# Attention output in token order with the router's logits as extra columns, and a new order in the first expert tile, on one core

## The chip, the cores and the metric

The kernel runs on one core of a Trainium2 chip. Its time is device microseconds of one execution; the figure is the median of three runs. A profiled execution gives the trace that is read here. The engines are TensorE (PE, with PEld for the loads of its stationary operand), VectorE (DVE), ScalarE (ACT), GpSimd (POOL) and SyncE (SP), which issues most of the DMAs.

## The reference, cut to what matters

A gated linear attention (4 batches, 8 heads, 768 tokens, head size 48) feeds a mixture of 8 experts (top 1, width 1024) and then a gated MLP with RMS norm (width 1536).

```python
for t in range(S):                                    # attention
    state = f[:, :, t, :, None] * state + np.einsum('bhd,bhe->bhde', k[:, :, t], v[:, :, t])
    y[:, :, t] = np.einsum('bhd,bhde->bhe', q[:, :, t], state)
...
logits = x @ w_gate + modality_bias[modality_id]      # experts, x is y with the heads side by side
e_idx = np.argmax(logits, axis=1)
out[mask] = gate_w[mask, None] * (np.maximum(x[mask] @ w1[e], 0.0) @ w2[e])
...
g = xn @ w_gate; val = xn @ w_val                     # MLP
return (silu * val @ w_out).astype(np.float32)
```

## The kernel before, in words

**Attention.** The work is cut into 24 tiles: 6 chunks of 128 tokens (`c`) times 4 batches (`b`), each with all 8 heads as 4 pairs (`PR`). A pair's two heads lie at partitions 0 to 47 and 64 to 111. Every engine runs the same list of steps (`steps`), one for each tile, and in one step it handles stages of several tiles: `tile(c, b, back)` is the tile `back` steps ago. TensorE, in one step: transposes k of the tile one back (`ks_ps`, L739), its scores k by q (`sc_ps`, L747), then for the tile three back x and the logits (L770), and for the tile two back `growth` (L704, what the chunk adds to the state) and `read`: the state read (L720) and the values (L727), which sum y transposed, channels by tokens, in `yT_ps`. ScalarE copies `yT_ps` to `yT` (L565), and L770 multiplies `yT` by `turn_gate`, an identity beside the router's weights: 96 columns of x in token order and 8 of logits for each pair of heads. ScalarE copies x out (L552), VectorE sums the logits over the pairs (L631). VectorE also makes kT and qT from q, k and factors (L601, L602), runs the scan of the decays (L589), masks the scores (L610) and adds growth to the state (L618, two operations, one for each head of the pairs). For each chunk it then picks the experts (`choose`), TensorE counts (`count`, L118 and L119), VectorE turns the counts to rows (`place`), and GpSimd scatters the rows of x into a region of DRAM for each expert (L138). SyncE loads q, k and the decay's logits of a tile (`load_qkf`, two DMAs of 288 KB) and v (`load_v`, 192 KB), the first once the buffer's tile four back is done, the second two tiles later.

**Ahead.** After the fourth chunk the kernel picks the expert with most tokens so far and loads its weights (`load_weights`) and first rows, so that the first expert tile can start when the attention ends. Every fp32 operand of the expert stage is split into a high part (cast, ScalarE, `hi_...`) and a low part (difference, VectorE, `lo_...`), and three matmuls take the place of one.

**Experts.** `tiles` runs a tile "first", then a loop of "middle" tiles, then "last", each of 256 tokens. On TensorE a tile is `hidden(0)`, `hidden(1)`, `gather_y(0)`, `hidden(2)`, `gather_y(1)`, `hidden(3)`, `gather_y(2)`, `gather_y(3)` with the transposes of the next tile's x before one of the last (`turn_x`, L1779). In the first tile VectorE also places the last chunk's tokens, makes the table that tells SyncE which expert and which rows the next tiles take (`table_of_tiles`), the rows of the tiles (`rows_of_tiles`), and for each token its row of y (`rows_of_tokens`, L1627 to L1639) and its gate (`gates_of_tokens`, L1643). SyncE loads the next expert's weights and x once the table is there. GpSimd makes the low parts of the MLP's weights in six thirds (L1410), which arrive through a three-slot buffer (`load_third`), and after each scatters four tiles' token rows. Order comes from each engine's program order and semaphores.

Of the kernel before, what the change touches and what calls it, by code (L numbers as in the profile page):

```python
# [23 lines left out]
XG = 2 * D + E  # L24
# [221 lines left out]
def attention(nc, qkf, v, w_gate, modality, bias, ident, rt, first, w1, w2, decay, flag, x_regions):  # L246
# [9 lines left out]
    with ExitStack() as ctx:  # L256
# [11 lines left out]
        v_in = sb("v_in", [P, B, DM])  # L268
# [16 lines left out]
        state = sb("state", [P, B, PR, P])  # L285
        grown = sb("grown", [P, B, PR, P])
        fade = sb("fade", [P, B, PR])
        yT = sb("yT", [P, 2, PR, P])
        turn_gate = sb("turn_gate", [P, PR, XG])
# [3 lines left out]
        ks_ps = ps("ks_ps", [P, PR, P])  # L293
        sc_ps = ps("sc_ps", [P, 2, 2, PR, P])
        yT_ps = ps("yT_ps", [P, PR, P])
        ds_ps = ps("ds_ps", [P, 512])
        x_ps = ps("x_ps", [P, 512])

        def x_pairs(n):
            bank = yT_ps[:].rearrange("p j t -> p (j t)") if n == NT - 1 else x_ps  # L300
            return bank[:, 0:PR * XG].rearrange("p (j r) -> p j r", j=PR)

        rt_ps = x_ps[:, PR * XG:PR * XG + 2 * E].rearrange("p (i e) -> p i e", i=2)
        flag_ps = ds_ps[:, DM:DM + 1]
# [24 lines left out]
        yT_zero = sem("yT_zero")  # L329
        yT_kept = sem("yT_kept")  # L330
        x_copied = sem("x_copied")
        x_kept = sem("x_kept")
        x_done = sem("x_done")
# [13 lines left out]
        def steps(step):  # L347

            for c in range(CH):
                for b in range(B):  # L350
                    step(c, b, c % 2)
            for b in range(B):
                step(CH, b, 0)
# [22 lines left out]
        CONSTS = 7  # L376
# [27 lines left out]
        def _(sp):  # L404
# [7 lines left out]
            def load_v(c, b, n):  # L412

                wait_past(sp, y_done, n - 3)
                sp.dma_start(v_in[:, b], v[n]).then_inc(v_landed[b], 16)
# [16 lines left out]
            sp.wait_ge(consts, CONSTS)  # L432
            for par in range(2):
                sp.dma_start(turn_gate[par * PAD:par * PAD + D, :, 2 * D:XG], w_gate[par]).then_inc(wg_in, 16)
# [17 lines left out]
        def _(pool):  # L452
# [8 lines left out]
                                    pattern=[[1, P]], channel_multiplier=-1).then_inc(consts, 1)  # L461
            set_pads(nc.gpsimd, 3)
            nc.gpsimd.memset(turn_gate[:, :, 2 * D:XG], 0.0).then_inc(consts, 1)
# [3 lines left out]
            pool.wait_ge(consts, 4)  # L467
            nc.gpsimd.tensor_copy(turn_gate[:, :, 0:2 * D].rearrange("p j (r d) -> p j r d", r=2),
                                  ident[:].rearrange("p (o r t) -> p o r t", o=1, r=2)[:, :, :, 0:D].broadcast_to([P, PR, 2, D])
                                  ).then_inc(consts, 1)  # L470
# [13 lines left out]
            def step(c, b, half):  # L484
                if not (at(c, 0) or at(c, 1)):


                    pool.wait_ge(marks, (c - 1) * Routing.PLACED)
                    if not at(c, CH):

                        pool.wait_ge(x_kept, (c - 1) * B + b + 1)
                    pool.sem_inc(ordered, 1)
                    rt.scatter(nc, half, b, x_regions).then_inc(ended if at(c, CH) else scattered[b], 16)

            steps(step)
# [5 lines left out]
        def _(act):  # L501
# [12 lines left out]
            def step(c, b, half):  # L514
# [11 lines left out]
                if (t := tile(c, b, 1)) and t[2] < GROWN:  # L526
                    _, s, n = t
                    act.wait_ge(k_turned, n + 1)
                    wait_past(act, ds_done, n - 3)
                    nc.scalar.copy(ks[:, s, :, 0:ROWS], ks_ps[:, :, 0:ROWS]).then_inc(ks_done, 1)  # L530
                if (t := tile(c, b, 3)) and t[2] < GROWN:
# [4 lines left out]
                    for j in range(PR):  # L536
                        last = nc.scalar.activation(state[:, s, j], grown[:, s, j], ACT.Copy,
                                                    scale=fade[:, s, j:j + 1])
                    last.then_inc(state_done, 1)
                if at(c, CH) and b == 1:  # L540
                    first.hi_x(nc, act, xT_ps, ahead_sems)
                    kept(tile(c, b, 2), ks_ps)
                    first.hi_w1(nc, act, 3, ahead_sems)
                if t := tile(c, b, 3):
                    _, s, n = t
                    act.wait_ge(x_done, n + 1)
                    slot = half if b == B - 1 else 1 - half
                    if not (at(t[0], 0) or at(t[0], 1)):

                        act.wait_ge(scattered[s], (t[0] - 1) * 16)  # L550

                    nc.scalar.copy(rt.x[:, slot, s, :].rearrange("p (j r) -> p j r", j=PR),  # L552
                                   x_pairs(n)[:, :, 0:2 * D]).then_inc(x_copied, 1)
                if at(c, CH) and b == 0:
                    for g in range(2):
                        first.hi_w1(nc, act, g, ahead_sems)
                if (t := tile(c, b, 2)) and not (at(c, CH) and b == 1):
                    kept(t, yT_ps)
# [1396 lines left out]
```

## Time and profile before

| what | value |
|---|---|
| median of 3 runs | 860.41 us (859.09 to 861.08) |
| profiled execution, its own time | 857.94 us |
| its span | 856.2 us |
| TensorE busy | 821.0 us (96%) |
| VectorE busy | 471.3 us (55%) |
| ScalarE busy | 385.9 us (45%) |
| GpSimd busy | 127.4 us (15%) |

The shares are means over stages: the attention ends at about 150 us, the experts at about 400, and the MLP takes the rest. What the change touches lies in the first 200 us, so rows from there are read stretch by stretch. Times in rows are microseconds from the span's start.

### The profile page before, as it was taken

The page shows a single profiled execution, that of the slowest core. Times are in us where ns is not written, and L with a number is a line of the kernel's source. Part 1 is how long each engine was busy: PE and PEld are TensorE (multiplying, and loading weights), DVE is VectorE, ACT ScalarE, POOL GpSimd, SP SyncE. Part 2 cuts the span into 40 slices and gives each one's busy share as a digit, 9 for nine tenths or more (in the row PEclk, how much of TensorE's full clock was granted, in tenths as well). Part 3 has the DMA queues.
Part 4 walks back from the last instruction along what each step waited for, and adds up shares of the span by engine and source line. Part 5 has one row for each costly group of instructions (what it writes and reads, how often), then busy time and mean ns, then how long its engine had stood idle before and what let it go on. Part 6 is the DMA issues. An engine that isn't in the chain of part 4 may idle for free.

```text
span 856.2 us, 15107 instructions
## 1 busy us (share of the span) xinstructions
PE 821.0 (96%) x5300; PEld 750.8 (88%) x5300; DVE 471.3 (55%) x782; ACT 385.9 (45%) x742; POOL 127.4 (15%) x143
## 2 busy tenths in 40 slices
PE   6899997789999999989999999999999999999997
PEld 6788886779999999989888888888888888888887
DVE  8999997778767666643544343343334334333332
ACT  5888886455665555553323312331231223123112
POOL 3012113248444000010000200100020010001001
PEclk9999999999999999999999999999999999999999
DMA  9877756698987787732000100200020000000000
GB/s 190 175 157 181 169 133 240 224 364 251 306 257 244 263 319 268 243 98 71 22 1 14 61 1 1 73 0 0 0 73 0 0 37 0 0 0 37 0 0 37
DMA packets 44086, 96.54 MB, mean 113 GB/s; under 512 B 9168, under 2 KB 25040, under 8 KB 43920
## 3 DMA queue, kind: packets, MB, share of 16 engines
q1 hardware_dynamic: 39952, 85.81, 34.2%
q0 software_dynamic: 3840, 9.47, 3.1%
q10 hardware_dynamic: 256, 0.79, 0.3%
q8 instruction: 21, 0.34, 0.2%
q14 instruction: 17, 0.14, 0.1%
HBM read 76.75 MB, written 19.29 MB: 112 GB/s over the span
## 4 chain that ended last, share of the span: by engine, by line
PE 78%; issue 2%; DVE 1%; DMA 1%; SPq 0%; POOL 0%; ACT 0%; DVEq 0%; ACTq 0%
PE h_ps L1771 16%; PE h_ps L1773 16%; PE h_ps L1772 16%; PE ym_ps L1771 7%; PE ym_ps L1773 7%; PE ym_ps L1772 7%; PE xTm_ps L1772 3%; PE xTm_ps L1771 3%; PE xTm_ps L1773 3%; PE xT_ps L1788 1%; PE xTm_ps L1779 1%; DMA w_in<-in_w 1%; POOL out L1434 0%; ACT w_hi L1452 0%; SPq L1292 0%
## 5 line engine op out<-in xcount | busy, mean ns | idle before, releaser
L1746 DVE TENSOR_TENSOR gs<-h_ps,sig 128x512 f32<-128x512 f32 x72 | 49.8, 691 | 176.2 <-ACT sig L1546 176.2
L1546 ACT ACTIVATE sig<-h_ps 128x512 f32<-128x512 f32 x72 | 43.1, 598 | 159.5 <-PE h_ps L1773 159.5
L1557 ACT CAST h_hi<-hid 128x512 fp32r<-128x512 f32 x72 | 44.6, 620 | 149.6 <-DVE hid L1749 149.6
L1771 PE MATMUL h_ps<-x_hi,w_hi 128*128 128x256 f32 x312 | 89.3, 286 | 7.2 <-DVEq L1673 3.8
L1773 PE MATMUL h_ps<-x_lo,w_hi 128*128 128x256 f32 x312 | 89.2, 286 | 0.0
L1772 PE MATMUL h_ps<-x_hi,w_lo 128*128 128x256 f32 x312 | 89.0, 285 | 0.0
L1771 PE MATMUL h_ps<-w_hi,wg_hi 128*128 128x512 f32 x216 | 85.5, 396 | 0.0
L1773 PE MATMUL h_ps<-w_lo,wg_hi 128*128 128x512 f32 x216 | 84.6, 392 | 0.0
L1773 PE MATMUL h_ps<-w_lo,wv_hi 128*128 128x512 f32 x216 | 84.2, 390 | 0.0
L1771 PE MATMUL h_ps<-w_hi,wv_hi 128*128 128x512 f32 x216 | 84.0, 389 | 0.0
L1772 PE MATMUL h_ps<-w_hi,wv_lo 128*128 128x512 f32 x216 | 84.0, 389 | 0.0
L1772 PE MATMUL h_ps<-w_hi,wg_lo 128*128 128x512 f32 x216 | 83.9, 388 | 0.0
L1749 DVE TENSOR_TENSOR hid<-h_ps,gs 128x512 f32<-128x512 f32 x72 | 49.8, 692 | 56.9 <-PE h_ps L1773 56.9
L1771 PE MATMUL ym_ps<-w_hi,h_hi 128*128 128x384 f32 x208 | 72.4, 348 | 6.8 <-DVE h_lo L1683 3.3
L1655 DVE TENSOR_TENSOR w_lo<-w_in,w_hi 128x768 fp32r<-128x768 f32 x52 | 55.1, 1061 | 35.4 <-ACT w_hi L1452 35.2
L1759 DVE TENSOR_TENSOR h_lo<-hid,h_hi 128x512 fp32r<-128x512 f32 x72 | 49.8, 692 | 44.7 <-ACT h_hi L1557 44.7
L1773 PE MATMUL ym_ps<-w_lo,h_hi 128*128 128x384 f32 x208 | 70.6, 339 | 0.0
L1772 PE MATMUL ym_ps<-w_hi,h_lo 128*128 128x384 f32 x208 | 70.4, 339 | 0.0
L1771 PEld LDWEIGHTS h_ps<-x_hi,w_hi 128*128 128x128 f32 x312 | 60.4, 194 | 8.0 <-issue 4.1
L1773 PEld LDWEIGHTS h_ps<-x_lo,w_hi 128*128 128x128 f32 x312 | 60.3, 193 | 0.0
L1772 PEld LDWEIGHTS h_ps<-x_hi,w_lo 128*128 128x128 f32 x312 | 60.3, 193 | 0.0
L1683 DVE SCALAR_TENSOR_TENSOR h_lo<-h_ps,h_hi 128x512 fp32r<-128x512 f32 x52 | 35.9, 690 | 40.5 <-ACT h_hi L1475 40.5
(231 smaller groups left out, 1831.1 us busy)
## 6 DMA issues: line engine op xcount, KB each, us to landing
w_raw<-in_w SPq DMA_DIRECT2D x52, 384.0 KB, 5.1
w_in<-in_w SPq DMA_DIRECT2D x52, 384.0 KB, 5.4
qkf_in<-in_qkf SPq DMA_DIRECT2D x43, 288.0 KB, 5.0
y_sorted<-x_group SPq DMA_DIRECT2D x13, 384.0 KB, 3.4
v_in<-in_v SPq DMA_DIRECT2D x24, 192.0 KB, 4.6
x_regions<-zero_row SPq DMA_DIRECT2D x12, 384.0 KB, 3.4
x_group<-x_regions SPq DMA_DIRECT2D x12, 384.0 KB, 3.9
g_in<-in_wg SPq DMA_DIRECT2D x3, 768.0 KB, 7.7
```

The source lines that it names most:

```text
L1546: nc.scalar.activation(sig[:], g_ps, ACT.Sigmoid).then_inc(sig_done, 1)
L1557: nc.scalar.copy(h2_hi[:, fb % HELD], hid[:]).then_inc(h2_hi_done, 1)
L1655: nc.vector.tensor_tensor(w2_lo[:, 2 * g:2 * g + 2].rearrange("p b d -> p (b d)"), w2_in[:, g], w2_hi[:, 2 * g:2 * g + 2].rearrange("p b d ...
L1683: nc.vector.scalar_tensor_tensor(h_lo[:, g % 2], h_ps[:, g % 2], 0.0, h_hi[:, g % 2].bitcast(F32), ALU.max, ALU.subtract).then_inc(h_split, 1)
L1746: nc.vector.tensor_tensor(gs[:], g_ps, sig[:], ALU.mult).then_inc(gs_done, 1)
L1749: nc.vector.tensor_tensor(hid[:], v_ps, gs[:], ALU.mult).then_inc(hid_done, 1)
L1759: nc.vector.tensor_tensor(h2_lo[:, fb % HELD], hid[:], h2_hi[:, fb % HELD].bitcast(F32), ALU.subtract).then_inc(h2_split, 1)
L1771: nc.tensor.matmul(out, hi, rhs_hi, start=first, stop=False)
L1772: nc.tensor.matmul(out, lo, rhs_hi, start=False, stop=False)
L1773: return nc.tensor.matmul(out, hi, rhs_lo, start=False, stop=last)
L1779: mm = nc.tensor.transpose(xT_ps[:, k, s * P:(s + 1) * P], x_in[:, s, k * P:(k + 1) * P], ident[:])
L1788: mm = nc.tensor.transpose(xT2_ps[:, k % 2, q * P:(q + 1) * P], y_in[par][:, q, k * P:(k + 1) * P], ident[:])
```

## The change

Attention: v is loaded twice, in token order with 8 empty columns behind each head's 48 (`v_in`, `VG` = 56 columns a head) and transposed (`vT_in`, 192 KB). TensorE first multiplies `vT_in` by the router's weights (`gate_pair`), ScalarE copies the result into the 8 columns, and from there on logits are carried as further columns of v, of the growth and of the state. The scores and qT are now the stationary operands, and y comes out in token order with its logits (`x_heads`, two banks); yT, its copy and L770 are gone, and so are two clears at the start. The read moves one step later relative to k's transposes, but there is one stage fewer (`step_order` has 26 steps in place of 28). `choose` and `place` stand at other steps: the count, the placing and the scatters of a chunk come within the next chunk. The gates, vT and v of the first tile are loaded ahead of the third and fourth tile's q, k and f. At the end, the casts of w1 of the first expert stand in other steps.

First expert tile: all casts of w2 first; the count after half of `hidden(0)`; the first part of the table (`tiles_of_experts`) before the first low part of h; the load of x for the second tile after its first w1 load in place of the fourth; the casts of the first two thirds earlier; `rows_of_tiles` at the tile's end; `rows_of_tokens` on GpSimd, before its other work.

```diff
-        v_in = sb("v_in", [P, B, DM])
+        v_in = sb("v_in", [P, B, H, VG])
+        vT_in = sb("vT_in", [2 * D, B, PR, P])
...
+                sp.dma_start(vT_in[:, b].rearrange("p j t -> p (j t)"), vT[n]).then_inc(v_landed[b], 16)
+                sp.dma_start(v_in[:, b].rearrange("p h d -> p (h d)"), v[n]).then_inc(v_landed[b], 16)
...
+            sp.wait_ge(consts, GATES)
+            for par in range(2):
+                sp.dma_start(gate_pair[par * D:(par + 1) * D, :, par * E:(par + 1) * E], w_gate[par]).then_inc(wg_in, 16)
+            load_v(0, 0, 0)
             second_load(sp, 0)
-            load_v(0, 0, 0)
...
-                if (t := tile(c, b, 1)) and t[2] < GROWN:
+                if t := tile(c, b, 1):
                     _, s, n = t
                     act.wait_ge(k_turned, n + 1)
-                    wait_past(act, ds_done, n - 3)
-                    nc.scalar.copy(ks[:, s, :, 0:ROWS], ks_ps[:, :, 0:ROWS]).then_inc(ks_done, 1)
+                    if n < GROWN:
+                        wait_past(act, ds_done, n - 3)
+                        nc.scalar.copy(ks[:, s, :, 0:ROWS], ks_ps)
+                    nc.scalar.copy(v_in[:, s, :, D:VG], vg_ps.rearrange("p (h e) -> p h e", h=H)).then_inc(ks_done, 1)
...
-                    for r, d in ((0, 0), (PAD, D)):
-                        ds = ds_ps[:, 0:DM].rearrange("p (j e) -> p j e", j=PR)
-                        last = nc.vector.tensor_tensor(grown[r:r + D, s, :, r:r + D], ds[r:r + D, :, d:d + D],
-                                                       state[r:r + D, s, :, r:r + D], ALU.add)
-                    last.then_inc(grown_done, 1)
...
+                    nc.vector.tensor_tensor(grown[0:ROWS, s], ds_ps[0:ROWS], state[0:ROWS, s], ALU.add).then_inc(grown_done, 1)
...
+                    nc.vector.tensor_reduce(rt.logits[:, n, :], x_heads[:, :, :, D:VG].rearrange("p r j e -> p e r j"),
+                                            AX.XY, ALU.add).then_inc(x_kept, 1)
...
-            nc.vector.memset(grown[:], 0.0).then_inc(filled, 1)
-            nc.vector.memset(yT_ps[:], 0.0).then_inc(yT_zero, 1)
-            dve.wait_ge(filled, 4)
+            dve.wait_ge(filled, 3)
...
                 wait_past(pe, grown_done, n)
                 for j in range(PR):
-                    mm = nc.tensor.matmul(ds_ps[0:ROWS, 2 * D * j:2 * D * (j + 1)], ks[:, s, j, 0:ROWS],
-                                          v_in[:, s, 2 * D * j:2 * D * (j + 1)], start=True, stop=True)
+                    for par in range(2):
+                        r, end = (0, PAD) if par == 0 else (PAD, ROWS)
+                        mm = nc.tensor.matmul(ds_ps[r:end, j], ks[:, s, j, r:end], v_in[:, s, 2 * j + par],
+                                              start=True, stop=True)
                 mm.then_inc(ds_done, 1)
 
-            def read(c, b, t, acc):
-                cc, s, n = t
+            def read(cc, s, n):
+                if n < GROWN:
+                    growth(s, n)
+
+                wait_past(pe, x_kept, n)
+                if cc > 0:
+                    wait_past(pe, state_done, n - 3)
+                    for j in range(PR):
+                        for par in range(2):
+                            r = PAD * par
+                            nc.tensor.matmul(x_heads[:, par, j], qT[r:r + D, s, j], state[r:r + D, s, j], start=(j == 0), stop=False,
+                                             skip_group_check=True)
                 pe.wait_ge(masked, n + 1)
-                if at(c, 0):
-                    pe.wait_ge(consts, CONSTS)
-                pe.wait_ge(v_landed[s], (cc + 1) * 16)
-                if n < GROWN and n > 0:
-                    growth(s, n)
-
-                wait_past(pe, state_done, n - 3)
-                if not at(cc, 0):
-                    for j in range(PR):
-                        nc.tensor.matmul(acc[0:ROWS, j], state[0:ROWS, s, j, 0:ROWS], qT[0:ROWS, s, j], start=(j == 0), stop=False,
-                                         skip_group_check=True)
-                if at(cc, 0):
-                    pe.wait_ge(yT_zero, 1)
                 for j in range(PR):
                     for par in range(2):
-                        h, r = 2 * j + par, PAD * par
-                        mm = nc.tensor.matmul(acc[r:r + D, j], v_in[:, s, D * h:D * (h + 1)],
-                                              scores[:, s % 2, par, j], start=at(cc, 0), stop=(at(cc, 0) or j == PR - 1),
-                                              skip_group_check=True)
+                        mm = nc.tensor.matmul(x_heads[:, par, j], scores[:, s % 2, par, j], v_in[:, s, 2 * j + par],
+                                              start=(cc == 0 and j == 0), stop=True, skip_group_check=True)
                 mm.then_inc(y_done, 1)
...
+                    if n == 0:
+                        pe.wait_ge(wg_in, 32)
+                    pe.wait_ge(v_landed[s], (cc + 1) * 32)
+                    wait_past(pe, ks_done, n)
+                    for j in range(PR):
+                        mm = nc.tensor.matmul(vg_ps[:, 2 * E * j:2 * E * (j + 1)], vT_in[:, s, j], gate_pair[:, j], start=True, stop=True)
+                    if n < GROWN:
+                        pe.wait_ge(scaled, n + 1)
+                        for j in range(PR):
...
-                    for j in range(PR):
-                        mm = nc.tensor.matmul(x_pairs(n)[:, j], yT[0:ROWS, s % 2, j], turn_gate[0:ROWS, j],
-                                              start=True, stop=True)
...
+                        if g == 1:
+                            sp.wait_ge(scattered, 16 * B)
+                            load_x(1)
...
-            hi_w2(0, 0)
+            for g in range(GR):
+                hi_w2(0, g)
...
-                    hi_w2(0, 2)
-                    act.wait_ge(shifted, 1)
-                    nc.scalar.activation(prob, biased, ACT.Exp).then_inc(exp_ready, 1)
-                    nc.scalar.preload_act_table_set("sigmoid_and_others")
-                    hi_w2(0, 3)
+                    for i in range(EARLY):
+                        hi_third(i)
...
-                    rows_of_tokens()
+                    rows_of_tiles()
...
+                        if place == "first" and g == 0 and i == 1:
+                            pe.wait_ge(marks, Routing.CHOSEN)
+                            rt.count(nc, pre_ps, cnt_ps).then_inc(counted, 1)
...
+            def rows_of_tokens():
+                steps = [0]
+
+                def step(ins):
+                    ins.then_inc(pos_ready, 1)
+                    steps[0] += 1
...
+                def over_experts(a, half):
+                    while half:
+                        step(nc.gpsimd.tensor_tensor(a[:, :, 0:half], a[:, :, 0:half], a[:, :, half:2 * half], ALU.add))
+                        half //= 2
+
+                pool.wait_ge(rows_ready, 1)
+                moved, up = rt.chosen_all, moved_up[:].rearrange("p (o e) -> p o e", o=1)
+                nc.gpsimd.tensor_tensor(moved_up[:], first.one[:], tokens_before[:], ALU.mult).then_inc(pos_ready, 1)
+                nc.gpsimd.tensor_scalar(first_row[:], first.expert_f[:], float(REGION), None, ALU.mult).then_inc(pos_ready, 1)
+                nc.gpsimd.tensor_scalar(first_end[:], first.expert_f[:], float(REGION), float(TM), ALU.mult, ALU.add).then_inc(pos_ready, 1)
+                steps[0] = 3
+                step(nc.gpsimd.tensor_tensor(moved[:], rt.chosen_all[:], per_expert(to_y[:]), ALU.mult))
+                over_experts(moved[:], E // 2)
+                over_experts(up, E // 2)
+                step(nc.gpsimd.tensor_scalar(in_first[:], rt.row_all[:], first_row[:, 0:1], None, ALU.is_ge))
+                step(nc.gpsimd.tensor_scalar(pos_f[:], rt.row_all[:], first_end[:, 0:1], None, ALU.is_lt))
+                step(nc.gpsimd.tensor_tensor(in_first[:], in_first[:], pos_f[:], ALU.mult))
+                step(nc.gpsimd.tensor_tensor(in_first[:], in_first[:], per_token(moved_up[:, 0:1]), ALU.mult))
+                step(nc.gpsimd.tensor_tensor(pos_f[:], moved[:, :, 0], rt.row_all[:], ALU.add))
+                step(nc.gpsimd.tensor_tensor(pos_f[:], pos_f[:], in_first[:], ALU.subtract))
+                step(nc.gpsimd.tensor_scalar(pos[:], pos_f[:].rearrange("p c b -> p (c b)"), float(TM - 1), None, ALU.add))
```

## Rows read from the trace of the kernel before

**Rows 1.** Busy us of each engine by stretch (windows): clock, DMA share, GB/s last.
```profile
20.00:40.00 20.00, 16.09 (x184) 13.99 (x184) 19.15 (x35) 16.92 (x45) 0.00 (x0) 1.00 0.88 180
...
100.00:120.00 20.00, 19.59 (x219) 17.69 (x219) 18.98 (x44) 18.11 (x49) 4.62 (x4) 1.00 0.81 175
...
200.00:220.00 20.00, 20.00 (x146) 19.98 (x145) 14.93 (x15) 13.36 (x20) 11.62 (x9) 1.00 0.87 272
```

**Rows 2.** TensorE in order of time, one attention step: start, us, line, out<-in.
```profile
82.39 0.60 PE L739 MATMUL ks_ps<-ident,kT 112*128 112x112 f32 x4
82.93 1.16 PE L747 MATMUL sc_ps<-qT,kT 48*128 48x128 f32 x16
84.02 1.14 PE L770 MATMUL x_ps<-turn_gate,yT 112*128 112x104 f32 x8
84.99 0.94 PE L704 MATMUL ds_ps<-v_in,ks 128*112 128x96 f32 x8
85.77 1.05 PE L720 MATMUL yT_ps<-qT,state 112*112 112x128 f32 x8
86.76 1.08 PE L727 MATMUL yT_ps<-scores,v_in 128*48 128x128 f32 x16
87.77 0.60 PE L739 MATMUL ks_ps<-ident,kT 112*128 112x112 f32 x4
```

**Rows 3.** TensorE in order of time, the count of one chunk.
```profile
95.24 0.36 PE L118 MATMUL x_ps<-upto,before 128*128 128x8 f32 x2 [0.41 <-issue]
95.46 0.37 PE L119 MATMUL x_ps<-upto,ones_r 128*128 128x8 f32 x2
95.68 1.12 PE L770 MATMUL x_ps<-turn_gate,yT 112*128 112x104 f32 x8
```

**Rows 4.** TensorE in order of time: tile 0, tile 4, tile 20.
```profile
13.65 0.60 PE L739 MATMUL ks_ps<-ident,kT 112*128 112x112 f32 x4 [2.24 <-DVE qT L602]
...
31.30 0.57 PE L739 MATMUL ks_ps<-ident,kT 112*128 112x112 f32 x4 [0.78 <-ACT ks L530]
...
121.80 1.16 PE L747 MATMUL sc_ps<-qT,kT 48*128 48x128 f32 x16
```

**Rows 5.** Groups by line, 0 to 190 us: busy us, mean ns of one.
```profile
L589 DVE TENSOR_TENSOR_SCAN run<-neg_log,cap 128x516 f32<-128x516 f32 x24 | 29.4, 1227 | 1.4 <-ACT neg_log L512 1.3
L610 DVE TENSOR_TENSOR scores<-sc_ps,tri 128x1024 f32<-128x1024 f32 x24 | 28.8, 1201 | 0.2 <-PE sc_ps L747 0.2
...
L618 DVE TENSOR_TENSOR grown<-ds_ps,state 48x192 f32<-48x192 f32 x40 | 14.0, 350 | 0.3
...
L552 ACT COPY x_group<-x_ps 128x384 f32<-128x384 f32 x23 | 10.6, 462 | 2.6 <-PE x_ps L770 2.6
```

**Rows 6.** The start: first load of v, its landing, a clear on VectorE.
```profile
4.51 0.42 SPq L415 DMA_DIRECT2D v_in<-in_v  x1
...
DMA to landing us min/median/max: 8.6/8.6/8.6
...
7.46 1.76 DVE L682 MEMSET grown<- 128x2048 f32 x1 [0.37 <-issue]
```

**Rows 7.** The attention's last logits and the first expert matmul, by time.
```profile
149.33 0.19 DVE L631 TENSOR_REDUCE logits<-yT_ps 128x8 f32<-128x32 f32 x1 [0.70 <-ACT x_group L552]
...
152.54 0.36 PE L1771 MATMUL h_ps<-x_hi,w_hi 128*128 128x256 f32 x1 [3.76 <-DVEq L1673]
```

**Rows 8.** TensorE's waits in the first two expert tiles, by time.
```profile
169.90 0.44 PE L1771 MATMUL ym_ps<-w_hi,h_hi 128*128 128x384 f32 x1 [1.83 <-DVE h_lo L1683]
...
183.68 0.66 PE L1771 MATMUL ym_ps<-w_hi,h_hi 128*128 128x384 f32 x1 [2.98 <-issue]
```

**Rows 9.** The chain that ended last: start, us, what.
```profile
167.23 5.99 DMA w_in<-in_w
```

**Rows 10.** VectorE at the end of the first expert tile, by time.
```profile
178.70 0.16 DVE L1627 SCALAR_TENSOR_TENSOR moved_up<-one_expert,tokens_before 128x8 f32<-128x8 f32 x1
...
181.26 0.34 DVE L1643 TENSOR_REDUCE total<-scratch 128x24 f32<-128x192 f32 x1
```

More of the change, by code:

```diff
@@ L482, in _ @@
                                     pattern=[[1, P]], channel_multiplier=-1).then_inc(rt_made, 1)
[L484 to L495, printed above, removed]
+            for g in range(CH - 1):
+                pool.wait_ge(marks, (g + 1) * Routing.PLACED)
+                pool.sem_inc(ordered, 1)
+                for b in range(B):
+                    if g < CH - 2:
+                        pool.wait_ge(x_kept, (g + 1) * B + b + 1)
+                        pool.sem_inc(ordered, 1)
+                    rt.scatter(nc, g % 2, b, x_regions).then_inc(ended if g == CH - 2 else scattered[b], 16)
             for b in range(B):
@@ L541, in step @@
                     first.hi_x(nc, act, xT_ps, ahead_sems)
[L542 to L553, printed above, removed]
@@ L567, in _ @@
+                if at(c, CH - 1) and b == B - 1:
+                    first.hi_w1(nc, act, 0, ahead_sems)
+                if at(c, CH):
+                    for g in (1,) if b == 0 else (2, 3):
+                        first.hi_w1(nc, act, g, ahead_sems)
             nc.scalar.preload_act_table_set("natural_log_exp_and_others")
@@ L573, in _ @@
                 neg_logs(0, b, b)
-            steps(step)
+            for c, b in step_order():
+                step(c, b)
         @block.vector
@@ L773, in step @@
-                if (t := tile(c, b, 2)) and not (at(c, CH) and b == 1):
-                    read(c, b, t, yT_ps)
-                if at(c, CH) and b == 0:
-                    first.turn(nc, pe, xT_ps, ident, ahead_sems)
-            steps(step)
+            for c, b in step_order():
+                step(c, b)
 def general_attention(nc, qkf, v, w_gate, ident, rt, first, w1, w2, x_rows, flag, x_regions):
@@ L1531, in body @@
                 next_w2(3)
-                if place == "first":
-                    hi_third(1)
                 if place == "middle":
@@ L1692, in next_w2 @@
                         lo_w2(j + 1, g)
+                if place == "first":
+                    tiles_of_experts()
                 lo_h(0)
@@ L1706, in body @@
                     lo_w2(0, 2)
-                    lo_w2(0, 3)
-                    rows_of_tiles()
-                else:
+                if place == "last":
+                    dve.wait_ge(norm_in, 16)
+                    apply(0, 0)
+                if place == "middle":
                     next_w1(1)
@@ L1816, in body @@
                 hidden(0)
-                if place == "first":
-                    pe.wait_ge(marks, Routing.CHOSEN)
-                    rt.count(nc, pre_ps, cnt_ps).then_inc(counted, 1)
                 hidden(1)
```

252 lines of the change are left out of this document (106 added, 146 removed).

## The prediction

> **What bounds the kernel now.** I read the busy time by stretch first. In the attention (13.65 to 149.5 us) TensorE is busy 19.59 of 20 us and VectorE 18.98 [rows 1]; ScalarE is at 18.11, so all three are nearly full, and the DMA engines are too (0.81 to 0.88 of their time, for 175 to 180 GB/s). From 200 us on TensorE is busy 20.00 of 20, and the change leaves that work alone. So the question is what the change does to TensorE's work per attention tile, to the two ends of the attention, and to the first two expert tiles.
>
> Next, TensorE's order of time for one tile. One step runs from the transposes at 82.39 to the next at 87.77: 5.38 us, without a gap [rows 2]. Its parts, start to start: transposes of k 0.54, scores 1.09, x and logits from yT (L770) 0.97, growth (L704) 0.78, state read (L720) 0.99, values (L727) 1.01. The matmuls are fp32, each recorded as two passes. Per pass this is 0.12 for L770 (128 stationary columns, 104 moving), 0.098 for growth (112 and 96), and 0.063 and 0.068 for values and scores, which use half of the array each, two at a time.
>
> What does a pass cost when almost nothing moves? The routing count shows it: four passes with a 128x128 stationary and 8 moving columns go from 95.24 to 95.68, 0.110 each [rows 3]. Eight moving columns cost as much as 104, so what is paid for is the load of 128 columns. The Trainium skill (TensorE: Matmul & The Clock Gate, LDWEIGHTS) gives a load as its columns over 1.2, 107 ns for 128; by that rule the trace agrees, and the terms below would come out some 3% lower.
>
> From the transposes of tile 4 (31.30) to the scores of tile 20 (121.80) are 90.5 us [rows 4], 16 tiles: 5.66 a tile, with the counts and short waits in it.
>
> **The change, part by part: TensorE's step.** Values and logits now leave in token order: the scores (128x128) are the stationary operand and 56 columns of v and gate move.
> - Removed: L770, 0.97, and L727, 1.01. Added for them: 8 matmuls, 16 passes on the whole array with 128 stationary columns: 16 x 0.110 = 1.76, and 0.1 for leaving the half-array mode (L720 takes 0.99 for 8 passes that should take 0.89, before such a change): 1.86. This is the heart of the forecast. Half-array pairing is lost and the moving operand's shortness buys nothing.
> - Added: v times gate, 4 matmuls with 128 stationary columns and 16 moving, 8 x 0.110 = 0.88.
> - Growth: 8 matmuls in place of 4, in column halves. Not in the trace in this form; nearest is L727 (same halves, 48 stationary columns), 1.01 for 16 passes. Below, 0.75, if a pass took 0.098 x 56/112 = 0.049. I take 0.95.
> - State read: 8 matmuls in row halves, 128 stationary columns. Nearest is L747 (same shape of stationary, row halves), 1.09. Below, 0.85, as 56 columns move and not 128. I take 1.09, since the loads are the same.
> - Transposes 0.45 (they follow a whole-array part now), scores 1.09.
> Sum: 0.88 + 0.45 + 1.09 + 0.95 + 1.09 + 1.86 = 6.32 against 5.38. Bounds 5.85 and 6.6 (with L770's 0.12 for each whole-array pass).
>
> The other engines get shorter. VectorE: two adds of 0.35 [rows 5] become one over 224 columns, about 0.38; it saves some 0.35 a tile, from 5.37 (18.98/20 of 5.66) to about 5.0. ScalarE loses the copy of yT and gains a smaller one. Neither is the bound, so their saving is worth nothing while TensorE needs 6.3. But VectorE now waits each step for the copy of x, which waits for the values. Behind that wait stand clamp, kT, qT, scan and mask, and the factors of ScalarE that kT needs: copy 0.46, scan 1.23, mask 1.20 for 1,024 columns [rows 5], kT and qT as much again for 2 x 512, factors an estimated 1.3 for their 1,032 columns, and 0.3 for logits: an estimated 5.7 us after the values. The mask is first needed by the values of the next step, 6.3 later: the wait costs nothing, and would from a chain of over 6.3 on (the choice of experts, once in four steps, comes near it).
>
> The 90.5 us [rows 4] become: 16 x 6.32 = 101.1, five counts of 0.44 = 2.2, less 1.1 for the state read that tile 3 hasn't: 102.2. **+11.7 us** (+4 to +16).
>
> **Start and first chunk.** A clear of 1.76 at 7.46 [rows 6] and a smaller one leave VectorE, which would put factors and kT some 2 earlier than now (first transposes 13.65 [rows 4]). But TensorE's first work is now v times gate, which waits for v and vT of tile 0. Today v of tile 0 is issued at 4.51 and takes 8.6: it lands at 13.1 [rows 6]. In the new order the two gate loads, vT and v go on SP's queue ahead of tile 2's and tile 3's q, k and f, which land later; what is ahead of v is about the same number of bytes. So the start is about where it was, at 13 to 13.5. The gain of VectorE is lost on this wait. Each tile now loads 576 + 224 + 192 = 992 KB in place of 768, and needs them a step earlier. Up to v of tile 4 that is some 6.3 MB; at the 180 to 190 GB/s of this stretch it lands at 35 to 37; TensorE alone would come there at about 33 (2.7 for the first step, 5.2 to 5.3 for the next three). I take 34.5 against 31.30: **+3.2** (0 to +5).
>
> **End of the attention.** From the scores of tile 20 to the last logits 27.7 us pass (121.80 to 149.52 [rows 4, 7]). After: growth, state and values of tile 19 3.9 and scores 1.1; tiles 21 and 22 4.9 each (no growth, no transposes), count 0.44; tile 23 2.0, transposes of x 0.7, the read of 22 3.0, the read of 23 3.0; copy, and then on VectorE lo of the third w1 group, 2.3 behind. 26.1: **-1.6** (-4 to +1). One step fewer pays for the dearer ones. From the last logits to the first expert matmul 3.0 pass [rows 7]; that stays.
>
> **First expert tile.** w2's casts all come first; that ends the wait of 1.83 before the third gather_y (169.90 [rows 8]), and the count half a group earlier brings the table about 1 us forward. But the second tile starts when w2's first group has landed and been split: the load of 5.99 us from 167.23 [rows 9] is its releaser. It is still issued behind four w1 loads and now a load of x too, so I take 0.9. Then TensorE sits 2.98 us until 183.68 [rows 8], because VectorE does rows_of_tokens (from 178.70) and the gates (from 181.26 [rows 10]) before that tile's first h_lo. The wait goes by about 1: 2.56 us of rows_of_tokens leave, 1.2 of rows_of_tiles come. On GpSimd, behind the last scatters, they are seventeen small dependent operations; at two to three times VectorE's 2.56 for eleven they take some 6 to 7 us, and what is queued there (the first wg_lo, then the scatters of token rows) starts about 4 later. The load of the fourth third waits for that wg_lo on SP's queue, and the third tile's padding and weights stand behind it: also 3 to 4 later, with an estimated 10 us of slack. If that slack weren't there, the second tile's end would give 3 back. **-1.5** (-5 to +1).
>
> **Sum.** 11.7 + 3.2 - 1.6 - 1.5 = +11.8 us on the profiled execution's 857.94 (span 856.2 and 1.7 around it): 869.7. The median of the runs is 2.5 above that execution, so the same sum gives 872 there; I say 871.
>
> **Rivals.**
> - *Passes go at the half-array pace (faster).* If the 24 new whole-array passes cost 0.063 like L727's, values are 1.01 and v times gate 0.5, the step is 5.1, and VectorE's 5.0 with its waits bounds at 5.2. Place: every step; it decides once a whole-array pass costs under 0.08. Then 16 x (5.2 - 5.66) = -7.4, chunk 0 +1, end -4, experts -1.5: about -12, 848.5. For it: these passes move 56 columns. Against it: the count's 0.110 with 8 columns [rows 3]. 0.09.
> - *All unknown prices at their lower bound.* Step 5.85, chunk 0 not held by loads, clock and waits of the second expert tile mended: +4 + 0 - 3 - 4, about -2 to +1: 859. 0.11.
> - *DMA bounds.* 992 KB in and 192 KB scattered are 1.21 MB a tile. At 175 to 180 GB/s that is 6.7 to 6.9 us, above TensorE's 6.43; at 0.81 to 0.88 of busy time these rates aren't yet the limit, which would be 205 to 216, 5.6 to 5.9. If it is, +5 to +7 more: 877. 0.10.
> - *TensorE's loads bound, as summed.* 863 to 876. 0.70.
>
> Range: 859 to 880. Faster by over 0.2% (1.7 us, about what a measurement of this kernel can tell from no change) 0.14 (the first rival and half of the second), within 0.05, slower 0.81.
>
> **What the profile after would show.** A step of TensorE of 6.3 us in the middle, values 1.86 for 16 passes of 128 stationary columns, v times gate 0.88; TensorE still at 19 of 20 or more, VectorE and ScalarE with idle time before the logits and the copy of x; scores of tile 20 near 137. First TensorE work waiting for v or the gates at 13; the end of the first expert tile without a wait before the third gather_y. Wrong if whole-array passes come closer than 0.1 us, or if waits of VectorE or DMA stand between them.

## The result, and the profile after

The changed kernel takes 982.9 us (median of 4 runs, 980.65 to 987.1) where the kernel before took 859.75 on the same chip (4 runs, 858.43 to 861.08): ratio 1.1438, 95% interval [1.1395, 1.1481]. The forecast was 871.0, its range 859 to 880. The sign is right and the size is far off: 123 us in place of 11. Of the runs below, one of e3 (980.39) and one of e9 (921.3) took over 1.5% longer than their fellows; the medians given count them, the ratios don't.

The page of the profiled execution (span 978.9 us; 24.5 us to a slice) shows where to look:
```profile
PE   6999999999988999999989999999999999999998
...
PEclk8555555555578999999999999999999999999999
```
TensorE's granted clock, in tenths of full speed, falls in the first slice and stands at half until 281 us; later it is at the lower level only for some us about 300. The windows, with the granted clock in the third column from the end:
```profile
20.00:40.00 20.00, 20.00 (x130) 18.51 (x132) 9.40 (x19) 6.97 (x22) 0.00 (x0) 0.50 0.82 176
100.00:120.00 20.00, 20.00 (x144) 18.55 (x144) 10.29 (x22) 8.67 (x26) 0.96 (x1) 0.50 0.43 112
200.00:220.00 20.00, 20.00 (x144) 18.66 (x143) 10.57 (x29) 8.67 (x26) 2.41 (x2) 0.50 0.35 92
260.00:280.00 20.00, 14.64 (x75) 14.23 (x76) 8.32 (x29) 6.19 (x9) 1.73 (x8) 0.50 0.24 80
280.00:300.00 20.00, 16.38 (x110) 16.03 (x109) 13.73 (x32) 12.22 (x16) 3.59 (x4) 0.93 0.79 280
```
Before, the same stretches had 1.00, and from 100 to 120 us VectorE was busy 18.98 of 20 and ScalarE 18.11 [rows 1]. Now TensorE is busy 20.00 of 20 at 0.50, which is 1.2 GHz and not 2.4, and VectorE has half of its time free. TensorE alone sets the pace, at the lower clock. One step, TensorE in order of time:
```profile
90.91 0.99 PE L715 MATMUL turn_ps<-ident,kT 112*128 112x112 f32 x4
91.83 2.08 PE L722 MATMUL sc_ps<-qT,kT 48*128 48x128 f32 x16
93.84 1.10 PE L680 MATMUL ds_ps<-v_in,ks 128*64 128x56 f32 x16
94.87 1.96 PE L694 MATMUL x_ps<-state,qT 48*128 48x56 f32 x16
96.76 3.66 PE L699 MATMUL x_ps<-v_in,scores 128*128 128x56 f32 x16
100.22 1.85 PE L711 MATMUL turn_ps<-gate_pair,vT_in 96*128 96x16 f32 x8
101.90 0.99 PE L715 MATMUL turn_ps<-ident,kT 112*128 112x112 f32 x4
```
From transposes to transposes 10.99 us, against 5.38 before [rows 2]. The scores, which the change doesn't touch, take 2.01 start to start and took 1.09. The values take 3.46 for 16 passes, 0.216 each.

Where the 122.7 us of span (978.9 less 856.2) lie, by the landmarks of [rows 4, 7]: transposes of tile 4 at 47.90 against 31.30, **+16.6**; from there to the scores of tile 20, at 225.71, 177.8 against 90.5, **+87.3**; from there to the last logits (270.78) 45.1 against 27.5, **+17.5**; first expert matmul at 275.05, 4.3 behind, against 3.2, **+1.1**; from it to the end 703.9 against 703.7. All of it is in the attention, and nothing in the experts.

How it begins:
```profile
12.60 1.04 PE L711 MATMUL turn_ps<-gate_pair,vT_in 96*128 96x16 f32 x8 [1.89 <-DMA v_in<-in_v]
13.48 0.58 PE L715 MATMUL turn_ps<-ident,kT 112*128 112x112 f32 x4
13.99 1.38 PE L722 MATMUL sc_ps<-qT,kT 48*128 48x128 f32 x16
18.87 1.89 PE L711 MATMUL turn_ps<-gate_pair,vT_in 96*128 96x16 f32 x8 [3.50 <-DMA v_in<-in_v]
```
```profile
14.00:15.00 1.00, 1.00 (x17) 1.00 (x16) 0.58 (x2) 0.12 (x1) 0.00 (x0) 0.90 0.96 188
15.00:16.00 1.00, 0.37 (x4) 0.08 (x2) 1.00 (x2) 0.97 (x2) 0.00 (x0) 0.50 0.98 167
```
TensorE's first real work starts 1.05 us earlier than before, after 1.89 us of waiting for v, as forecast. Then it stands 3.50 us for v and vT of tile 1. The clock fell ahead of that second wait, while tile 0's scores ran: 0.90 from 14 to 15 us, 0.50 behind. A v-times-gate group of eight passes takes 1.04 ahead of the fall and 1.89 behind it.

Two theories follow. *Gap*: the waits at the start made the clock fall, and that is all. *Step*: the new step doesn't hold the full clock. The first is mended by a few matmuls that fill the waits, the second isn't. The kernel before waits 2.24 us at the same place, ahead of 13.65 [rows 4], and its profiled execution has 1.00 all through the attention.

### The profile page after: what moved, and what is told of

Its sections match the earlier page's. It is cut to its first block, busy times and chain, and to the rows that moved or that the text cites. A ratio compares the mean times of both kernels' runs of the same rounds, so it can differ in the third digit from the quotient of the medians.

```text
span 978.9 us, 15783 instructions
## 1 busy us (share of the span) xinstructions
PE 952.0 (97%) x5620; PEld 880.8 (90%) x5620; DVE 457.1 (47%) x749; ACT 371.9 (38%) x742; POOL 129.2 (13%) x159
## 4 chain that ended last, share of the span: by engine, by line
PE 67%; DMA 2%; SPq 1%; issue 1%; DVE 1%; POOL 0%; ACT 0%; ACTq 0%; DVEq 0%
PE h_ps L1755 14%; PE h_ps L1754 14%; PE h_ps L1756 14%; PE ym_ps L1754 6%; PE ym_ps L1756 6%; PE ym_ps L1755 6%; PE xTm_ps L1754 3%; PE xTm_ps L1756 3%; PE xTm_ps L1755 3%; PE xT_ps L1771 1%; PE xTm_ps L1762 1%; DMA x_group<-x_regions 1%; DMA w_in<-in_w 1%; POOL out L1436 0%; DMA x_regions<-zero_row 0%
## 5 line engine op out<-in xcount | busy, mean ns | idle before, releaser
L699 PE MATMUL x_ps<-v_in,scores 128*128 128x56 f32 x384 | 87.9, 423 | 0.0
L699 PEld LDWEIGHTS x_ps<-v_in,scores 128*128 128x128 f32 x384 | 83.7, 330 | 2.5
L537 ACT COPY x_group<-x_ps 128x384 f32<-128x384 f32 x24 | 11.5, 479 | 151.6 <-PE x_ps L699 151.6
```

The source lines that it names most:

```text
L537: nc.scalar.copy(rt.x[:, cc % 2, s, :].rearrange("p (j r d) -> p r j d", j=PR, r=2), x_heads[:, :, :, 0:D]).then_inc(x_copied, 1)
L699: mm = nc.tensor.matmul(x_heads[:, par, j], scores[:, s % 2, par, j], v_in[:, s, 2 * j + par], start=(cc == 0 and j == 0), stop=True, skip ...
```

## The experiments

**e1 and e2: one half of the change each.** e1 has the attention of before and the new first expert tile; e2 the new attention and the expert tile of before.

> The attention of the kernel before with the new first expert tile. Both theories of the loss (the new attention step, the gap at its start) lie in the attention, so this run should be near the time of before: 857 to 860 by the sum of the prediction (-1.5 us), granted clock 1.00 through the attention. If the new order of the experts were what lowers the clock or costs the time, it would be above 870.

> The new attention with the expert stage of before. Theory 'attention': all of the loss is here, 980 to 985 us, granted clock 0.50 from about 15 to 280 us. Rival 'experts': near 860.

Measured: e1 861.13 us, ratio 1.0004 [0.9991, 1.0017]. e2 982.83, ratio 1.1414 [1.1393, 1.1435]. The attention costs everything.

Some traces of the old attention with the new experts bear on the gap theory too. Windows of e8 (described below), whose attention is that of before:
```profile
16.00:18.00 2.00, 2.00 (x15) 1.77 (x14) 1.81 (x3) 1.35 (x4) 0.00 (x0) 0.50 1.02 199
22.00:24.00 2.00, 2.00 (x25) 1.74 (x24) 1.40 (x5) 2.00 (x6) 0.00 (x0) 1.00 1.09 209
```
There TensorE waited 3.62 us ahead of 13.73, the clock was at 0.50 from 14 to 20 us, and it came back. So a fall at the start isn't peculiar to the new attention; that the clock then stays down is.

The experts' half wins nothing, though two of TensorE's waits did shrink. TensorE's waits from 150 to 240 us in the kernel before (total, times, longest), then in e1:
```profile
PE h_ps L1771 <- DVEq L1673: 3.8, 1, 3.8
PE ym_ps L1771 <- DVE h_lo L1683: 3.3, 2, 1.8
PE ym_ps L1771 <- issue: 3.0, 1, 3.0
PE h_ps L1771 <- DVE x_lo L1661: 0.7, 1, 0.7
```
```profile
PE h_ps L1788 <- DVEq L1690: 5.2, 1, 5.2
PE h_ps L1788 <- DVE x_lo L1678: 3.9, 1, 3.9
PE xTm_ps L1796 <- DMA x_group<-x_regions: 1.1, 1, 1.1
PE ym_ps L1788 <- issue: 0.9, 1, 0.9
PE ym_ps L1788 <- DVE h_lo L1700: 0.5, 1, 0.5
```
The waits for h_lo and of issue went from 6.3 to 1.4. The wait for the second tile's x_lo grew from 0.7 to 3.9, and 1.7 more came in the third tile. The 1.7 come from GpSimd's queue, since e8, which moves that work, hasn't got them; GpSimd, then SyncE, of e1, by time:
```profile
182.44 0.21 POOL L1407 TENSOR_TENSOR moved_up<-one_expert,tokens_before 128x8 f32<-128x8 f32 x1 [19.22 <-DVE at_row L1656]
...
190.35 5.23 POOL L1446 TENSOR_TENSOR wg_lo<-g_in,wg_hi 128x512 fp32r<-128x512 f32 x3
```
```profile
195.61 0.36 SPq L1318 DMA_DIRECT2D g_in<-in_wv  x1
198.81 0.40 SPq L1282 DMA_DIRECT2D x_regions<-zero_row  x1
```
The token rows take 7.9 us on GpSimd. They can't begin before VectorE's at_row (182.44), and the first wg_lo stands behind them. SyncE's load of the fourth third is at 195.61 (187.60 before) and the third tile's padding at 198.81 (190.80).

**e3: fill the wait.** 34 warm-up matmuls in place of 22 at the start, and 30 plain ones behind the first scores:
```
if n == 0:
    for _ in range(30):
        nc.tensor.matmul(sc_ps[:, 1, 0, 0], tri[:], tri[:], start=True, stop=True)
```


> The changed kernel with more clear-up matmuls at the start (34 in place of 22, and 30 after the first scores) that fill TensorE's idle stretches before 19 us; their results are not used. Theory 'gap' (the clock fell because TensorE waited 3.5 us for v and vT of tile 1, and only for that): the clock stays at 1.00 in the attention and the time is about 870. Theory 'step' (TensorE's work in the new step does not hold the higher clock, whatever it starts at): the clock falls to 0.50 some us later all the same, 975 to 985 us.

Measured: 965.2 us, ratio 1.1188 [1.1165, 1.121]. The windows:
```profile
18.00:20.00 2.00, 2.00 (x12) 2.00 (x12) 2.00 (x4) 1.54 (x5) 0.00 (x0) 0.54 1.17 220
20.00:30.00 10.00, 10.00 (x109) 9.68 (x107) 3.78 (x5) 1.89 (x5) 0.00 (x0) 1.00 1.02 216
...
40.00:50.00 10.00, 10.00 (x131) 9.29 (x131) 9.69 (x22) 8.85 (x27) 0.00 (x0) 1.00 0.98 200
50.00:52.00 2.00, 2.00 (x14) 2.00 (x14) 2.00 (x5) 1.53 (x5) 0.00 (x0) 0.64 0.99 220
52.00:54.00 2.00, 2.00 (x16) 1.72 (x16) 1.87 (x4) 1.97 (x6) 0.00 (x0) 0.50 0.97 168
...
100.00:120.00 20.00, 20.00 (x138) 19.06 (x139) 7.34 (x19) 6.25 (x19) 2.51 (x3) 0.50 0.43 103
```
The filling didn't spare the start: the clock was at the lower level for some 3.5 us between 16 and 20 us, while the plain matmuls ran (0.54 from 18 to 20). It came back, held at 1.00 from 20 to 50 us, and then fell with TensorE busy all the time: the last wait had ended at 13.86. TensorE had just ended the first step with a state read. So the waits at the start aren't what keeps the clock down for 250 us, and the step theory stands. The time is 10 us under its 975 to 985, for the 30 us at the full clock.

**e4: the same passes, twice the columns.** Each values matmul moves 112 columns, its head's 56 and the next head's, whose results nobody reads:
```
-mm = nc.tensor.matmul(x_heads[:, par, j], scores[:, s % 2, par, j], v_in[:, s, 2 * j + par],
+mm = nc.tensor.matmul(x_heads[:, par, j], scores[:, s % 2, par, j],
+                      v_in[:, s, 2 * j + par:2 * j + par + 2].rearrange("p h d -> p (h d)"),
...
```
(v_in has one head more, set to zero, and x_heads leaves 112 columns for each head.)

> The changed kernel, but each values matmul moves 112 columns in place of 56 (the next head's v and logits with its own; the second half of the result is not used), same 16 passes with the same stationary operands. Theory 'step': this run holds or regains 1.00 in the attention; then the step is near 6.3 us as summed in the prediction, and the time 865 to 880. Theory 'gap': the gap at 15.4 us is still there, the clock stays at 0.50, and the time is 980 or, with the longer passes, up to 985.

Measured: 882.29 us, ratio 1.0249 [1.019, 1.0307]. The clock falls at 15 us, again while tile 0's scores run, is back at 1.00 from 30 us and stays there to 148 us, and a step takes 5.94. The time is 2 us above the step theory's 865 to 880. More work in each pass makes the kernel 100 us faster.

**e5 and e7: the two ends.** e5 is e4 with the filling of e3. e7 is e5 with v of tile 22 loaded in between the weights read ahead:
```
-first.load_weights(sp, e, w1, w2, ahead_sems)
-for b in range(2):
-    load_v(*tile(CH, b, 2))
+first.load_w1(sp, e, w1, ahead_sems)
+load_v(*tile(CH, 0, 2))
+first.load_w2(sp, e, w2, ahead_sems)
+load_v(*tile(CH, 1, 2))
```


> The changed kernel with both edits at once: each values matmul moves 112 columns and TensorE is kept busy at the start by 34 instead of 22 warm-up matmuls and 30 plain ones behind the first scores. Theory (the step decides whether the clock is held, and with 112 columns it is): no fall at 15 us, granted clock 1.00 from 20 to 146 us, steps of 5.9 us; against 882.3 with the wide values alone it gains what the first steps lost at the lower clock (15 to 30 us, some 4 of a chunk-0 step of 4.9 that ran at half speed, about 8): 870 to 876. The wait for v of tile 22 behind the eight weight loads, some 2.3 us, and the low clock after it stay. Rival (the fall at 15 us costs nothing by itself, since loads of v set the pace there): 880 to 884.

> As the wide values without the gap at the start, and SyncE issues v of tile 22 between the four w1 loads and the four w2 loads of the expert read ahead, not behind all eight. Theory (the wait of 2.33 us at 147.7 us and the fall of the clock to 0.50 from 150 to 166 us are one chain, begun by v of tile 22 that lands late): no wait there, clock 1.00 through the last tiles, first expert matmul about 2.3 + 8 us earlier than without it; 862 to 868 with the wide values and no gap (against 870 to 876 without this edit). Rival (the last tiles' waits for VectorE's logits set the end anyway): within 2 us of the kernel without this edit.

Measured: e5 880.97, ratio 1.0243 [1.0213, 1.0273], the same as e4. e7 872.18, ratio 1.0139 [1.0109, 1.0168]: 8.8 less for the order of two loads by the medians, 4.6 by the profiled executions (880.56 and 875.93, the slowest of e7's four). Both are above their forecasts, 870 to 876 and 862 to 868; e5 is where its rival had it.

e3 and e5 are the cleanest pair: the same filling, values of 56 columns in one and 112 in the other. e3's clock falls at 50 us and the kernel takes 965, e5 has 1.00 from the start to 147 us and takes 881. Between these two the width of the values passes decides.

In e5 the 30 plain matmuls ran from 16.15 to 22.95, past the landing of v of tile 1 (20.14 in e4). They took most of what the clock gave: transposes of tile 4 at 38.48, 39.71 in e4. At the other end e5 waits 3.40 us for v of tile 22 until 147.54 and runs at 0.50 from 148 to 157. e7 has no wait there, though the clock still falls from 150 to 153 with TensorE busy. Its first expert matmul comes at 167.93, against 172.37 and (e4) 177.07. Two steps of e7, TensorE by time:
```profile
93.41 0.98 PE L716 MATMUL turn_ps<-gate_pair,vT_in 96*128 96x16 f32 x8
94.23 0.58 PE L720 MATMUL turn_ps<-ident,kT 112*128 112x112 f32 x4
94.74 1.16 PE L727 MATMUL sc_ps<-qT,kT 48*128 48x128 f32 x16
95.83 0.67 PE L684 MATMUL ds_ps<-v_in,ks 128*64 128x56 f32 x16
96.44 1.10 PE L698 MATMUL x_ps<-state,qT 48*128 48x56 f32 x16
97.47 2.04 PE L703 MATMUL x_ps<-v_in,scores 128*128 128x112 f32 x16
99.34 0.98 PE L716 MATMUL turn_ps<-gate_pair,vT_in 96*128 96x16 f32 x8
...
136.95 1.16 PE L727 MATMUL sc_ps<-qT,kT 48*128 48x128 f32 x16
```
This is the new step at 2.4 GHz, with the values widened. The last row is the scores of tile 20, forecast "near 137"; that it fits is in part luck, as shown below.

**e6, e9, e10: what else brings the clock back?** All three leave the values at 56 columns. e6 issues the scores matmuls twice. e9 puts four plain matmuls (128x128 stationary, 128 columns, the whole array) ahead of the scores. e10 lets the state read move 112 columns.
```
+for _ in range(4):                                                        # e9
+    nc.tensor.matmul(sc_ps[:, s % 2, 0, 0], tri[:], tri[:], start=True, stop=True)
```


> The changed kernel, values matmuls of 56 columns as they are, but the eight scores matmuls of a tile are issued twice over (same operands, same place; the second overwrites the first with the same numbers). Theory A (what keeps the clock down is the narrow step as a whole, and any further wide work in it brings the clock back): 1.00 from 30 us or so, step 5.94 + 1.1 = 7.0 us, time 882 + 23 x 1.1 = about 907. Theory B (the clock stays at 0.50 whatever is added to the step as long as the state and values passes move 56 columns): step 10.98 + 2.0 = 13.0 us, time 983 + 23 x 2.0 = about 1030. Between the two, 930 to 1000, the clock would change back and forth.

> The changed kernel with four plain matmuls ahead of the scores of every tile (128x128 stationary, 128 columns moving, the whole array, into the place that the scores overwrite): 0.9 us more work of TensorE in a step, none of it of use. Theory A (the 0.50 clock comes of what the step as a whole gives the array to do, and whole-array passes that move 128 columns bring the clock back, where eight more half-array scores didn't): clock 1.00 from some 30 us on, step 5.94 + 0.9 = 6.85 us, time about 882 + 24 x 0.9 = 904, well under the 982.9 without the filler. Theory B (as long as the values matmuls move 56 columns the clock stays at 0.50): step 10.98 + 1.8 = 12.8 us, about 1025.

> The changed kernel with the state read, not the values, moving 112 columns (half-array matmuls, 16 passes a tile, results of the second 56 columns unused). Theory A (any eight matmuls of the step that move twice as much bring the clock back): once the state read begins (the second chunk, some 50 us) the clock goes to 1.00, step 5.9 to 6.0, about 890 to 900. Theory B (it has to be whole-array passes, as with the values): clock 0.50 for the most part, step 10.98 or a little less, 975 to 985.

Measured: e6 1012.39 us, ratio 1.176 [1.1729, 1.1791]; e9 906.04, 1.0516 [1.0487, 1.0544]; e10 985.26, 1.1458 [1.1433, 1.1483]. Windows of e6, e9 and e10, in this order:
```profile
100.00:120.00 20.00, 20.00 (x156) 18.86 (x155) 8.06 (x18) 5.26 (x17) 0.96 (x1) 0.50 0.40 94
...
140.00:160.00 20.00, 20.00 (x166) 18.66 (x162) 7.37 (x16) 6.32 (x19) 2.07 (x3) 0.59 0.43 118
```
```profile
60.00:80.00 20.00, 20.00 (x208) 18.93 (x209) 12.32 (x33) 11.87 (x35) 4.10 (x4) 0.85 0.60 157
100.00:120.00 20.00, 20.00 (x249) 19.01 (x249) 14.10 (x31) 11.93 (x38) 1.30 (x2) 1.00 0.63 163
```
```profile
100.00:120.00 20.00, 20.00 (x140) 18.57 (x141) 10.29 (x22) 8.66 (x26) 0.96 (x1) 0.50 0.47 112
```
Useless work of 1.0 us a step, done by the whole array, takes 77 us off the changed kernel (e9, as its theory A had it, 904), though e9 still had 0.50 from 59 to 66 us. More work on half of the array, one pair of heads at a time, doesn't: e10 stayed at 0.50, and e6 had the full clock only in places (0.59 from 140 to 160 us) and ended between its two forecasts, nearer 1030. e4 and e10 are the nearest to a pair: both add 56 columns to 16 passes of a step, on the whole array in e4 and on half of it in e10, and take 882 and 985 us. Which property of the passes the clock follows (which rows they use, how much they give the array to do) is not shown.

**e8, e11, e12: can the experts' half be made to pay?** e8, and e11 again in more rounds, work out the token rows behind the first third's wg_lo. e12 in addition casts x of the second tile ahead of its first w2 group.
```
 last.then_inc(g_split, 1)
+if i == 0:
+    rows_of_tokens()          # was ahead of the loop
```


> The attention of before with the first expert tile of the change, but GpSimd works out the token rows behind the differences of the first third of wg, not ahead of them. With them ahead the time was 861.13 against 861.11, with 8 us given to SyncE's fourth third of weights and a wait of 3.9 us of TensorE for x_lo of the third tile. Theory (the gain of the new order, waits of TensorE of 6.6 us down to 1.4, was given back by that delay): the fourth third is issued near 187.6 us as before, the 3.9 us wait goes, 857 to 859. Rival (the gain is taken by something else on the way, TensorE's pace of the casts and weights being set by the loads): 860.5 to 861.5.

> The attention of before with the first expert tile of the change and the token rows worked out behind the first third of wg: the kernel that gave 0.9988 [0.996, 1.0015], timed again in more rounds. Theory (a small gain is there): ratio 0.998, 858.5 where before gives 860.3. Rival (none): ratio 1.000 with an interval of 0.002.

> As the kernel with token rows later, and in the first expert tile ScalarE and VectorE cast x of the second tile ahead of its first group of w2 instead of behind it. With token rows later x_lo was made at 176.95 us, behind a w_lo whose load landed at 175.2, and TensorE waited 3.3 us for it until 178.04. Theory (that wait is the first one of the expert stage that sets the time): x_hi at 173.7, x_lo at 174.7, TensorE resumes near 175.7, 2.3 us earlier: 857 to 858, ratio 0.996 to 0.998. Rival (the load of w2's first group, 175.2, and the weights behind it become the wait of gather_y): no more than 0.5 us gained.

Measured: e8 859.84, ratio 0.9988 [0.996, 1.0015]; e11 861.38, 1.001 [0.9995, 1.0025]; e12 863.45, 1.0039 [1.0023, 1.0055]. In e8 the fourth third is at 188.89 and the third tile has no wait left. But the wait for x_lo, which I had put down to the late third, is in the second tile, and stays. TensorE by time, e8, then e12:
```profile
178.04 0.58 PE L1789 MATMUL h_ps<-x_hi,w_hi 128*128 128x256 f32 x1 [3.29 <-DVE x_lo L1679]
```
```profile
178.20 0.38 PE L1791 MATMUL h_ps<-x_hi,w_hi 128*128 128x256 f32 x1 [1.89 <-DVE x_lo L1680]
...
186.48 0.42 PE L1791 MATMUL ym_ps<-w_hi,h_hi 128*128 128x384 f32 x1 [3.70 <-issue]
```
With x first (e12) the wait shrinks from 3.29 to 1.89 and one of 3.70 comes before the second tile's gather. That fits the rival of e12, and the kernel is 0.4% slower. That the second tile's loads are what holds them all is argued from w2's first group (landed at 175.2 in e8), not shown.

The clock is a rival that no run separates. From 150 to 240 us, before and e8:
```profile
150.00:240.00 90.00, 80.09 (x545) 78.47 (x546) 67.38 (x116) 53.09 (x73) 43.14 (x40) 0.96 0.85 287
```
```profile
150.00:240.00 90.00, 83.30 (x556) 82.91 (x557) 64.69 (x107) 54.78 (x75) 53.99 (x58) 0.92 0.86 289
```
In e8 TensorE is idle 3.2 us less, but its mean clock is 0.92 and not 0.96: busy time times clock is 76.6 and 76.9, so in this pair of executions the lower clock took back what the shorter waits gave. In e11, the same kernel, the clock is 0.96, and that execution (856.14) is the fastest of its twelve. Differences of 1 to 3 us between two profiled executions can come from this alone. No version beats the kernel before.

## Why the prediction was wrong

**The step that failed** is "16 x 6.32 = 101.1", the middle of the attention: each term was a duration measured at a granted clock of 1.00, put into a step of other passes, and that this step would be granted the same clock was taken for given. No rival had it. The clock measured 0.50 from 15 to 281 us, and those 16 tiles took 177.8 us in place of 102.2. The start (+16.6 in place of +3.2) and the end of the attention (+17.5 in place of -1.6) ran at the lower clock too.

The Trainium skill (TensorE: Matmul & The Clock Gate, Part 1 on the clock gate) says that the clock follows how busy TensorE has been, and warns of idle gaps. Read as the busy column, this trace does not agree: 20.00 of 20, at 0.50. For loads the Trainium skill (same page, LDWEIGHTS) has columns over 1.2, 107 ns for 128. The values come near it at the full clock, 0.117 us a pass (e7), and are twice it at the lower, 0.216.

**At the full clock the heart of the sum holds, and the total fits by luck.** e7 is the changed kernel with the clock given back in nearly all of the attention, by wider values, filling and another order of v; its 872.2 stands beside 871. Its step, term by term (start to start, forecast in brackets): v times gate 0.82 (0.88), transposes 0.51 (0.45), scores 1.09 (1.09), growth 0.61 (0.95), state read 1.03 (1.09), values 1.87 (1.86): 5.93 against 6.32. The values moved 112 columns there; in e3, at 1.00 with 56, they took 1.83. So "moving operand's shortness buys nothing" is right, and the heart of the forecast stands. Growth is the mis-sized term: 0.038 a pass, under my lower bound of 0.049 (which makes 0.78 for 16, not the 0.75 in the prediction).

**Middle.** e7 goes from tile 4's transposes (40.76) to tile 20's scores (136.95) in 96.2 us: +5.7, not +11.7; 0.39 a step too dear explains it (16 x 0.39 = 6.2).

**Start.** VectorE's gain was lost on v, as said. Chunk 0 is +8.4 in e4, not +3.2: v of tile 1 lands at 20.14, and tile 1's step takes 8.9 at the lower clock where the next ones take 4.9. Without these 4.0 it would be +4.4, inside 0 to +5. In e5 it is +7.2, and in e7 +9.5: there the clock was at 0.50 from 17 to 20 us, so the same filling took 8.3 us and not 6.8, up to 25.2. The two errors of e7, +6.3 here and -6.0 in the middle, cancel. So its 872 doesn't confirm the parts of the sum. Its profiled execution took 875.9, a span 18.0 above before; from the first expert matmul on it has 706.3 us where before has 703.7.

**End of the attention.** Forecast -1.6. In e7 from tile 20's scores to the last logits (163.65) 26.7 us against 27.5: -0.8, with some 3 us of it at 0.50. From there to the first expert matmul it has 4.3, against 3.2, where the forecast had no change. The order of v behind the weights ahead cost 8.8 us in e5 by the medians and wasn't in my sum; a tile's v is now needed a step earlier.

**Experts.** Forecast -1.5, measured 0 (e1, 861.13 against 861.11). The waits named went, by 4.9. What took their place was half named: the delay on GpSimd and of the fourth third was put at 4 and 3 to 4 and is 8.0, as the token rows take 7.9; 1.2 of it was there already at the first expert matmul (153.78 against 152.54). The "10 us of slack" wasn't there in full, and 1.7 came back. The larger part, 3.2 at x_lo, I had not seen. The clock of these stretches wasn't in the sum either.

**Rivals.** Half-array pace: out, values 0.117 a pass. Lower bounds: half right; growth went below its own (0.61 against 0.75), the state read stayed above (1.03 against 0.85). DMA: out at this pace; e7's steps move 200 GB/s in 100 to 120 us without a wait of TensorE.

## What to carry to other kernels

A pass has two prices, one at each granted clock, and a sum of measured passes is a forecast only if the new mix is granted the old clock. Where a change puts short moving operands under full 128-column loads, look for a stretch in the trace with such a mix, and keep a rival that prices the whole stage at the other level. When a stage comes out far slower than its sum, read the clock row of the page before any wait.

If the clock has fallen although TensorE is full, waits aren't the first place to mend: here filling the start won 18 us, a filler of 1.0 us a step 77, and wider values 100. When a wait of a few us is taken away and no time is won, compare the granted clock of that stretch too.

## What the runs showed that I had not expected

- TensorE recorded busy 20.00 of 20 for 240 us with a granted clock of 0.50, and a fall from 1.00 to 0.50 at 50 us with no idle time in the 36 us ahead of it (e3).
- Eight whole-array matmuls (16 passes) moving 112 columns in place of 56 take the same 1.87 against 1.83 at the full clock, and the step then holds it; the same doubling on the half-array state read leaves 0.50 and costs 1.98 against 1.89 (e10).
- The growth in column halves, 128 rows with 64 stationary and 56 moving columns: 0.038 us a pass at the full clock (e7), 0.064 at the lower one (1.03 for 16), 1.7 times as much, where scores take 1.84 times (2.01 and 1.09) and values of 56 columns 1.89 times (3.46 and 1.83).
- Seventeen small operations on GpSimd, most of them waiting for the one before: 7.9 us, against 2.56 for VectorE's version.
